# Gate and value of two gated layers as seven block products in place of eight

**Profile.** One profiled execution on the slowest core, in us unless ns is written; L12 is line 12 of the kernel. 1 busy time (PEld: TensorE's weight loads), 2 busy tenths in 40 slices (PEclk: granted clock), 3 DMA queues, 4 the chain that ended last, 5 costly groups with the idle time before them and its releaser, 6 DMA issues.

```text
span 1043.2 us, 14288 instructions
## 1 busy us (share of the span) xinstructions
PE 1024.4 (98%) x5766; PEld 896.8 (86%) x5766; DVE 344.1 (33%) x636; ACT 312.6 (30%) x856; POOL 128.8 (12%) x79
## 2 busy tenths in 40 slices
PE   7999979999999999999999999999999999999998
PEld 5888858888888888899999888888888888999998
DVE  4899931113111311221221322242223222323322
ACT  5898853322111211211233421121112112212211
POOL 4233255420000000000025420000000000000000
PEclk8999989999999999999999999999999999999999
DMA  4444524202000200020043410020002000200000
GB/s 187 140 141 163 207 86 170 96 27 81 1 1 0 71 0 0 0 71 1 22 160 130 141 51 1 1 81 1 1 1 71 0 0 0 71 1 1 32 1 31
DMA packets 21163, 58.35 MB, mean 56 GB/s; under 512 B 1536, under 2 KB 5632, under 8 KB 21120
## 3 DMA queue, kind: packets, MB, share of 16 engines
q1 hardware_dynamic: 21120, 57.75, 16.1%
HBM read 43.59 MB, written 14.16 MB: 55 GB/s over the span
## 4 chain that ended last, share of the span: by engine, by line
PE 92%; DVE 3%; ACT 2%; issue 1%; POOL 1%; DMA 0%; DVEq 0%; SPq 0%; ACTq 0%
PE ps L822 19%; PE ps L823 19%; PE ps L824 19%; PE ps L841 9%; PE ps L842 9%; PE ps L843 9%; ACT p_loc L342 1%; PE ps L747 1%; PE ps L669 1%; PE ps L703 1%; PE ps L733 1%; DVE top L484 1%; PE ps L663 1%; POOL x_lo L326 1%; PE ps L690 0%
## 5 line engine op out<-in xcount | busy, mean ns | idle before, releaser
L822 PE MATMUL ps<-x_hi,w_slot 128*128 128x512 f32 (+1 forms) x952 | 350.0, 368 | 1.8 <-DVE x_lo L581 1.8
L824 PE MATMUL ps<-x_hi,w_slot 128*128 128x512 f32 (+1 forms) x952 | 350.0, 368 | 0.0
L823 PE MATMUL ps<-x_lo,w_slot 128*128 128x512 f32 (+1 forms) x952 | 349.9, 368 | 0.0
L625 DVE TENSOR_TENSOR prod<-ps,sig 128x512 f32<-128x512 f32 (+1 forms) x120 | 76.6, 638 | 380.3 <-PE ps L824 365.7
L822 PEld LDWEIGHTS ps<-x_hi,w_slot 128*128 128x128 f32 x952 | 179.2, 188 | 24.8 <-DVE x_lo L581 2.2
L824 PEld LDWEIGHTS ps<-x_hi,w_slot 128*128 128x128 f32 x952 | 179.1, 188 | 22.4
L823 PEld LDWEIGHTS ps<-x_lo,w_slot 128*128 128x128 f32 x952 | 179.1, 188 | 22.0
L841 PE MATMUL ps<-h_hi,w_slot 128*128 128x512 f32 (+1 forms) x480 | 176.4, 368 | 0.0
L843 PE MATMUL ps<-h_hi,w_slot 128*128 128x512 f32 (+1 forms) x480 | 176.2, 367 | 0.0
L842 PE MATMUL ps<-h_lo,w_slot 128*128 128x512 f32 (+1 forms) x480 | 176.2, 367 | 0.0
L430 ACT ACTIVATE sig<-ps 128x512 f32<-128x512 f32 (+1 forms) x120 | 66.7, 555 | 361.0 <-PE ps L824 357.9
(11 more groups left out here) (76 smaller groups left out, 597.0 us busy)
## 6 DMA issues: line engine op xcount, KB each, us to landing
w_raw<-in_weights SPq DMA_DIRECT2D x24, 768.0 KB, 4.3
qk_in<-in_qk_t SPq DMA_DIRECT2D x16, 576.0 KB, 4.3
x_raw<-activations SPq DMA_DIRECT2D x6, 1024.0 KB, 7.0
vw_in<-in_v_win SPq DMA_DIRECT2D x16, 320.0 KB, 3.2
activations<-x_out SPq DMA_DIRECT2D x16, 288.0 KB, 2.1
activations<-y_out SPq DMA_DIRECT2D x3, 1024.0 KB, 5.1
x_raw<-activations SPq DMA_DIRECT2D x4, 768.0 KB, 6.7
out<-y_out SPq DMA_DIRECT2D x3, 1024.0 KB, 5.1
```

The source lines that it names most:

```text
L625: nc.vector.tensor_tensor(prod[:, f % 2, 0:n], value, sig[:, 0:n], ALU.mult).then_inc(prod_done, 1)
L822: nc.tensor.matmul(ps[:, bank, 0:n], w[:, 0, :], x_hi[:, c, 0:n], start=(c == 0), stop=False)
L823: nc.tensor.matmul(ps[:, bank, 0:n], w[:, 0, :], x_lo[:, c, 0:n], start=False, stop=False)
L824: last = nc.tensor.matmul(ps[:, bank, 0:n], w[:, 1, :], x_hi[:, c, 0:n], start=False, stop=(c == DC - 1))
```

**Starting point.**

| what | value |
|---|---|
| time, median of 3 runs | 1043.9 us (1040.52 to 1045.59) |
| time of the profiled execution, and its span | 1045.01 us, 1043.2 us |
| mean granted clock of TensorE | 0.990 |
| TensorE busy | 1024.4 us, 98%, 5766 matmuls |
| VectorE busy | 344.1 us, 33%, 636 instructions |
| ScalarE busy | 312.6 us, 30% |
| GpSimd busy | 128.8 us, 12% |
| DMA queue of the loads and stores | 57.75 MB, 16.1% of 16 engines |
| chain that ended last | TensorE 92%, VectorE 3%, ScalarE 2% |

**Computes.**

```python
def reference(**kwargs):          # 4 batches, 8 heads, 576 positions, head size 64
    attn_out = _attn_ref(q, k, v)   # attention over means of 4 positions, each row repeated 4 times,
                                    # plus attention within |i - j| < 4
    x = np.ascontiguousarray(attn_out.transpose(0, 2, 1, 3)).reshape(B * S, H * D)   # 2304 x 512
    x = _moe_ref(x=x, **moe_kwargs)
    return _moe2_ref(x=x, **moe2_kwargs)

def _moe_ref(x, w_gate, w_val, w_out):      # 512 x 1536, 512 x 1536, 1536 x 512
    gate = 1.0 / (1.0 + np.exp(-(x @ w_gate)))
    val = x @ w_val
    return (gate * val @ w_out).astype(np.float32)

def _moe2_ref(x, w_gate, w_val, w_out):
    g = x @ w_gate
    silu = g * (1.0 / (1.0 + np.exp(-g)))
    val = x @ w_val
    return (silu * val @ w_out).astype(np.float32)
```

**Change tried.** Each layer now has three passes of 768 tokens, taken as two halves of 384 (six passes in all, 72 steps of one block of 128 hidden features). In a step the weights form a 2 by 2 block matrix (value and gate, by halves of the model dimension) and the activations another (halves of the model dimension, by halves of the tokens). Their product is formed by seven block products of 6 matmuls each instead of eight. The sums of blocks of the activations are made once per pass, the sums of blocks of the weights in the first pass of each layer (a "fresh" pass), by GpSimd. The prepared weight blocks are then stored to DRAM, and the other two passes of the layer load them from there, 1.84 MB of gate and value blocks and 0.52 MB of output blocks per step. VectorE reads the seven products out of PSUM and adds them up into gate and value in SBUF; the sigmoid is written to two PSUM banks. The output products of two hidden blocks are added in PSUM and then by VectorE to a sum in SBUF. All steps are written out, with no loop around the matmuls of the layers.

The diff, cut (`...` marks what is left out):

```diff
-EARLY_W = 4
+LAYERS = 2
+HALF = 384
+PAIR = 2 * HALF
+PASSES = TOKENS // PAIR
+LAST_PASS = LAYERS * PASSES - 1
+STEPS = LAYERS * PASSES * FB
+A11, A12, A22, S3, S2, S4, S1 = range(7)
+B11, B21, B22, T1, T3, T4, T2 = range(7)
+MATS = 7
+P1, P6, P7, P5, P2, P3, P4 = range(7)
+FACTORS = ((A11, B11), (S2, T2), (S3, T3), (S1, T1), (A12, B21), (S4, B22), (A22, T4))
+PLACE_A21, PLACE_A11, PLACE_A12, PLACE_A22 = range(4)
+B_ORDER = (B11, B21, B22, T1, T3, T2, T4)
+B_PLACE = {B11: (0, 0), B21: (1, 0), B22: (1, 1), T1: (0, 0), T3: (0, 1), T2: (1, 1), T4: (1, 0)}
+HI_AT = {1: 0, 2: 1, 3: 2, 6: 3, 7: 4, 8: 5, 9: 6}
+SUMS_AT = 4
+MAT_BANKS = 4
+ROT_BANKS = (4, 5)
+SIG_BANK = 6
+RING = 4
+END_BANKS = (4, 5, 0, 1, 2, 3, 4, 5)
...
+def fresh(F):
+    return F // FB % PASSES == 0
...
+            def reload_a(F):
+                n = nth(F)
+                sp.wait_ge(mat_done[P4], F - 1)
+                sp.wait_ge(a_stored[F % 2], 16 * (n // FB + 1) * (FB // 2))
+                sp.dma_start(a_mat[:, F % 2].rearrange("p s a c n -> p (s a c n)").bitcast(F32), a_kept[n // FB, n % FB]
+                             ).then_inc(a_loaded[F % 2], 16)
...
+            for F in range(STEPS):
+                p, f = F // FB, F % FB
+                if f == 0 and p < LAST_PASS:
+                    load_x(p + 1)
+                if F + 1 < STEPS and not fresh(F + 1):
+                    reload_a(F + 1)
+                if not fresh(F):
...
+                if p > 0 and f in (1, 2):
+                    store_y(p - 1, 2 * f - 1)
+                if p > 0 and f < 2:
+                    store_y(p - 1, 2 * f)
+                if fresh(F):
+                    if nth(F) + 2 < LAYERS * FB:
+                        load_o(nth(F) + 2)
+                    keep_o(F)
+                if F + 1 < STEPS and fresh(F + 1):
+                    keep_a(F + 1)
...
+            def split_a(F):
+                n, raw, mat = nth(F), a_raw[:, nth(F) % 2], a_mat[:, F % 2]
+                pool.wait_ge(a_hi, n + 1)
+                nc.gpsimd.tensor_tensor(mat[:, 1, 0:3].rearrange("p a c n -> p (a c n)"),
+                                        raw[:, 1:4].rearrange("p a c n -> p (a c n)"),
+                                        mat[:, 0, 0:3].rearrange("p a c n -> p (a c n)").bitcast(F32),
+                                        ALU.subtract).then_inc(a_lo, 1)
+            def sum_s(F):
+                n, raw = nth(F), a_raw[:, nth(F) % 2].rearrange("p a c n -> p a (c n)")
+                pool.wait_ge(a_lo, n + 1)
+                nc.gpsimd.tensor_tensor(raw[:, PLACE_A22], raw[:, PLACE_A21], raw[:, PLACE_A22], ALU.add).then_inc(s_sum, 1)
+                pool.wait_ge(s_sum, 4 * n + 1)
+                nc.gpsimd.tensor_tensor(raw[:, PLACE_A21], raw[:, PLACE_A11], raw[:, PLACE_A21], ALU.subtract).then_inc(s_sum, 1)
+                pool.wait_ge(s_sum, 4 * n + 2)
+                nc.gpsimd.tensor_tensor(raw[:, PLACE_A11], raw[:, PLACE_A22], raw[:, PLACE_A11], ALU.subtract).then_inc(s_sum, 1)
+                pool.wait_ge(s_sum, 4 * n + 3)
+                nc.gpsimd.tensor_tensor(raw[:, PLACE_A12], raw[:, PLACE_A12], raw[:, PLACE_A11], ALU.subtract).then_inc(s_sum, 1)
+            def split_s(F):
+                n, raw, mat = nth(F), a_raw[:, nth(F) % 2], a_mat[:, F % 2]
+                pool.wait_ge(s_hi, n + 1)
+                nc.gpsimd.tensor_tensor(mat[:, 1, 3:MATS].rearrange("p a c n -> p (a c n)"),
+                                        raw.rearrange("p a c n -> p (a c n)"),
+                                        mat[:, 0, 3:MATS].rearrange("p a c n -> p (a c n)").bitcast(F32),
+                                        ALU.subtract).then_inc(s_lo, 1)
...
+            def sums_t(p):
+                pool.wait_ge(b_lo, MATS * p + 3)
+                x11, x12, x21, x22 = (x_raw[:, k, :, HALF * t:HALF * (t + 1)] for k in range(2) for t in range(2))
+                nc.gpsimd.tensor_tensor(x11, x12, x11, ALU.subtract).then_inc(t_sum, 1)
+                pool.wait_ge(t_sum, 4 * p + 1)
+                nc.gpsimd.tensor_tensor(x12, x22, x12, ALU.subtract).then_inc(t_sum, 1)
+                pool.wait_ge(t_sum, 4 * p + 2)
+                nc.gpsimd.tensor_tensor(x22, x22, x11, ALU.subtract).then_inc(t_sum, 1)
+                pool.wait_ge(t_sum, 4 * p + 3)
+                nc.gpsimd.tensor_tensor(x21, x21, x22, ALU.subtract).then_inc(t_sum, 1)
...
+            for n in range(3):
+                split_b(0, n)
+            pool_qk(ROUNDS - 1, 3)
+            split_a(0)
+            sum_s(0)
+            sums_t(0)
+            split_s(0)
+            for n in range(3, MATS):
+                split_b(0, n)
+            for F in range(STEPS):
+                p, f = F // FB, F % FB
+                early = F + 1 < STEPS and fresh(F + 1)
+                if early:
+                    split_a(F + 1)
+                    sum_s(F + 1)
+                if fresh(F):
+                    split_o(F)
+                if f == SUMS_AT and p < LAST_PASS:
+                    sums_t(p + 1)
+                if early:
+                    split_s(F + 1)
...
+            for u in range(11, UNITS - 1):
+                unit(u, u % 2)
+                if u == 11:
+                    split_a(0)
+                    for n in range(3):
+                        split_b(0, n)
+                if u == 14:
+                    split_s(0)
+                    split_b(0, 3)
+                    split_b(0, 4)
...
+            def keep_p1(F):
+                act_e.wait_ge(mat_done[P1], F + 1)
+                if F > 0:
+                    act_e.wait_ge(gate_done, 2 * F - 1)
+                nc.scalar.activation(p1[:], ps[:, MATS * F % MAT_BANKS, 0:HALF], ACT.Copy).then_inc(p1_kept, 1)
+            def block_f(F):
+                p, f = F // FB, F % FB
+                early = F + 1 < STEPS and fresh(F + 1)
+                keep_p1(F)
+                if F == 0:
+                    take_rest(UNITS - 1)
+                if early:
+                    split_a(F + 1)
+                if fresh(F):
+                    split_o(F)
+                if f in HI_AT and p < LAST_PASS:
+                    split_b(p + 1, HI_AT[f])
+                if early:
...
+                    act_e.wait_ge(h_lo_done, F)
+                nc.scalar.activation(both, gate[:], ACT.Sigmoid).then_inc(sig_done, 1)
+                act_e.wait_ge(prod_done, F + 1)
+                if F == 0:
+                    for par in range(2):
+                        act_e.wait_ge(x_stored[par], 16 * UNITS // 2)
+                if F >= RING:
+                    act_e.wait_ge(y_done, 4 * (F - 2))
+                nc.scalar.activation(h_mat[:, F % RING, 0].rearrange("p (a t) -> p a t", a=2), both,
...
+            def block_f(F):
+                p, f, silu = F // FB, F % FB, F >= FB * PASSES
+                if F > 0:
+                    split_h(F - 1)
+                dve.wait_ge(mat_done[P6], F + 1)
+                dve.wait_ge(p1_kept, F + 1)
+                if F > 0:
+                    dve.wait_ge(u4_done, F)
+                nc.vector.tensor_tensor(u2[:], mat(F, P6), p1[:], ALU.add).then_inc(u2_done, 1)
+                dve.wait_ge(mat_done[P7], F + 1)
+                dve.wait_ge(u2_done, F + 1)
+                if F > 0:
+                    dve.wait_ge(value_done, 2 * F)
+                nc.vector.tensor_tensor(u3[:], mat(F, P7), u2[:], ALU.add).then_inc(u3_done, 1)
+                if F == 0:
+                    copy_pooled(UNITS - 1)
+                    combine(UNITS - 1, UNITS // 2 - 1, 1)
+                add_y(F, 0)
+                dve.wait_ge(mat_done[P5], F + 1)
+                dve.wait_ge(u3_done, F + 1)
+                if F > 0:
+                    dve.wait_ge(prod_done, F)
+                    dve.wait_ge(gate_done, 2 * F)
+                nc.vector.tensor_tensor(value[:, 1], mat(F, P5), u3[:], ALU.add).then_inc(value_done, 1)
+                nc.vector.tensor_tensor(u4[:], mat(F, P5), u2[:], ALU.add).then_inc(u4_done, 1)
+                dve.wait_ge(mat_done[P2], F + 1)
+                if F > 0:
+                    dve.wait_ge(silu_done if silu and F > FB * PASSES else sig_done,
+                                F - FB * PASSES if silu and F > FB * PASSES else F)
+                nc.vector.tensor_tensor(gate[:, 0], mat(F, P2), p1[:], ALU.add).then_inc(gate_done, 1)
+                add_y(F, 1)
+                dve.wait_ge(mat_done[P3], F + 1)
+                dve.wait_ge(u4_done, F + 1)
+                nc.vector.tensor_tensor(gate[:, 1], mat(F, P3), u4[:], ALU.add).then_inc(gate_done, 1)
+                if f in HI_AT and p < LAST_PASS:
+                    split_b(p + 1, HI_AT[f])
+                add_y(F, 2)
+                dve.wait_ge(sig_done, F + 1)
+                if silu:
+                    nc.vector.tensor_tensor(both, both, gate[:], ALU.mult).then_inc(silu_done, 1)
+                    dve.wait_ge(silu_done, F - FB * PASSES + 1)
+                dve.wait_ge(mat_done[P4], F + 1)
```

(217 more changed lines are left out.)

381 lines of the change are left out of this document (136 added, 245 removed).

**Predicted.** TensorE was taken to bound both layers: 1044 - 64 (products) + 10 (hidden blocks) + 10 (activation sums) + 5 (start) + 8 (tail and contention) = 1013 us. Predicted 1014 us, range 992 to 1046.

**Outcome.** The kernel now needs 1.2% less time.

The kernel after takes 1031.79 us (1027.71 to 1033.88, 4 runs) against 1043.21 us: 0.9879 of the time before, with a 95% interval of 0.9852 to 0.9906. That is a gain of about 11 us, clear of the noise, where 30 were forecast. The profiled execution took 1033.88 us, with a span of 1032.0 us.

What follows compares the result with a forecast made beforehand.

Steps and rivals of the forecast that it cites:

- waits for hidden blocks: In the layers' steps: VectorE, with little slack after the silu, makes hidden blocks late, some 10 us.
- sums of the activations' blocks, two passes: Fresh passes: GpSimd's 7 us of sums ahead of the last weight split stall TensorE about 5 us in each of two.
- start: Start of the layers: all seven activation blocks are needed before the first product, about 5 us more.
- contention and tail, all that is left: Whole kernel: tail and contention add perhaps 8 us.
- The gain of the products: TensorE in the layers: 72 steps of 66 matmuls at 0.173 us take 822 us, not 887, about 64 us less.
- VectorE with little slack: In each step of the layers: VectorE is busy 8.7 to 9.6 us of 11.4, which fits.
- The reloads: Loading 2.36 MB of kept weights per step takes at most 13 us, with almost a step of lead.
- The way to a slower kernel that the prediction named: Reloads or the VectorE, ScalarE and PSUM chain stretch every step 1.2 us, 86 us in all, to about 1065; slower 0.16.

Runs made afterwards that it cites:

- GpSimd's filler: Kernel before, plus GpSimd subtracting a block of zeros from itself from the attention's 15th unit on, in the first pass's instruction widths: 1052.42 us against 1044.88 us, 1.0075 times.

**Why the prediction was right in direction and wrong in size.**

The forecast was 1014 us (992 to 1046), faster with 0.8. The time lay in the range and on the forecast side, but the gain was 11 us where 30 were forecast. The forecast took 64 us off for the products and put 33 us on top for losses; the traces have 63.6 and 52.5 us.

| term of the forecast | forecast, us | measured, us |
|---|---|---|
| waits for hidden blocks | 10 | 1.5 |
| sums of the activations' blocks, two passes | 10 | 18.3 |
| start | 5 | 24.2 |
| contention and tail, all that is left | 8 | 8.5 |

**The gain of the products: right.** 4752 matmuls, all 384 wide, at 0.173 us were to take 822 us. From 330 to 600 us 1560 matmuls take 270 us in the trace after, 0.173 us each, so the work of the layers shrank by 64 us.

**VectorE with little slack, 10 us of waits for hidden blocks: the load was right, the waits were not there.** VectorE went from 344 to 755 us of busy time, and its instructions keep the durations that were forecast (0.56 us at 384, 0.96 at 768). In the layers TensorE waited for it once, for 1.5 us. By the code, a sum is wanted only when its PSUM bank comes round again, four products later, and a hidden block only in the step after its own, behind three products; the prediction gave no working for the 10 us. That this term came out too high made up for 8.5 us of the others: without it the forecast would have been 1004 us, further off. This was luck.

**The reloads: right.** They landed in 7.4 us (median) inside steps of 11.4, and beside 218 GB/s the matmuls kept their pace. Only the first two loads of a layer, behind stores and the load of x, took 11.9 to 14.0 us; TensorE waited 0.9 and 0.4 us for them in the first layer and 2.5 us in the second, where the step behind takes 15.7 us. The way to a slower kernel that the prediction named, every step longer by 1.2 us, did not come about.

**The sums of the activations' blocks, 5 us in each of two passes: the mechanism was right, the size was not.** Four sums of 1.9 us one after another stood ahead of the last weight split of the step, and the two steps took 20.0 and 21.1 us in place of 11.4, 18 us in all and not 10. With the four sums spread over four steps and placed behind the split the kernel took 1014.3 us and both steps 11.4 to 11.5 us. The forecast put the sums at 7 us and the stall at 5 of them; they took 7.5 us, and TensorE waited 6.1 and 7.1 us, so the steps had less slack than the 2 us taken off. It also left out what follows the wait: TensorE's granted clock fell to 0.5 while it stood, for 6.8 us in one pass and 10.2 in the other, and its matmuls then started 0.32 us apart in place of 0.173.

**The start, 5 us: this is the step that failed.** Measured, the first product came 15.8 us later and 8.4 us more were lost in the 36 us behind it, 24 us in all. The prediction looked for the cost of preparing the first pass in the wait of the first product for its seven activation blocks. That wait was not there: in the trace after the last block is ready at 153.1 us and the first product starts at 153.9, right behind the attention's matmuls. It was the attention that ended late, because the preparation ran inside it, and for that the prediction had no term. VectorE is in the loop of each attention unit, and its instructions with two inputs in SBUF stand while an instruction of GpSimd runs: in the last units a product of 116x244 took 1410 ns on average in place of 413.

Giving the kernel before this work of GpSimd alone made it slower by 7.5 us (1.0075 times, 1.0046 to 1.0103) and its attention by 8.0 us: about 4 us while VectorE was held at full clock, and as much again in the slow stretch of TensorE (granted clock 0.5) right behind it. Moving GpSimd's work behind the attention in the kernel after, with 2.7 us of ScalarE's rounding, brought the result of the 15th of 16 attention units from 155.1 to 142.6 us, and the units took 11 us less. The remaining 5 us of the attention's delay stay with 3.1 us of ScalarE's rounding between two units: 2.9 us of it stand on the chain that ended last, and the matmuls behind ran at half the clock. As a whole that kernel was slower, 1047.5 us in one run, since the first product then waited 25.1 us for the blocks.

The Trainium skill says under "SBUF — State Buffer", section "Who interferes with whom": a VectorE instruction with two SBUF inputs shares a read port with a GpSimd instruction that reads SBUF, the later one is held for the whole instruction, and `tensor_reduce` never contends. The traces agree on all three: an 8-element product with two SBUF inputs ended 0.02 us after GpSimd's instruction, 1.26 us after its own start, and the maximum over 976 elements took 1.16 us with and without GpSimd. The same section of the Trainium skill says that a VectorE instruction with at most one SBUF input, outside the modes that use both ports, does not contend, and so tells why VectorE's sums in the layers did not suffer: each of them has one input in PSUM, and they took 0.56 us whether GpSimd ran or not.

So the main cause of the measured outcome is this: seven products in place of eight took 64 us off TensorE, and the preparation of the blocks, placed where others wait for it, gave some 42 us of that back. 18 us went by the four sums in one step. 16 us went in the attention, 8 to 11 of them by GpSimd's work, which holds VectorE, with the slow stretch of TensorE behind it, and the rest with ScalarE's rounding. 8 us went in the first steps of the layers, where the third step's weights were also loaded late; with that load issued earlier the kernel took 1027.3 us, a gain of about 5 us that is uncertain by 3. With the sums spread and the load early, and the attention as it is, it took 1010.4 us.

What stays open: how the 9.4 us that were lost in the rest of the layers are shared between fresh steps of 12.2 us in the second layer and the begin of the reloads, which were only read from the trace; whether spreading the sums or placing them behind the split was what helped, since one edit did both; and whether the clock fell in the attention because TensorE stood waiting, which only the order in the traces suggests.

**What to carry to other kernels.**

Idle time of GpSimd is not free where VectorE has instructions with two inputs in SBUF on the critical path: count for each the rest of GpSimd's running instruction. But moving such work out of the way pays only if nobody then waits for it: behind the attention it cost more than it gave. Work that is made ahead belongs behind the piece that is wanted next, in portions that fit the slack of one step: the same four sums cost 18 us in one lump ahead of that piece, and nothing spread over four steps behind it. And price a wait of TensorE with the slow stretch that can come after it.

**What the runs showed of the hardware.**

- The hold goes both ways. In a fresh step of the second layer, VectorE's two-input instruction is first held by GpSimd (1.77 us where it takes 0.95 alone), and then GpSimd's split stretches (3.10 us where it takes 2.34 alone). Timeline of the kernel after:

```profile
688.67 1.29 POOL L433 TENSOR_TENSOR o_mat<-o_raw,o_mat 128x512 fp32r<-128x512 f32 x1
...
689.01 1.77 DVE L751 TENSOR_TENSOR b_mat<-x_raw,b_mat 128x768 fp32r<-128x768 f32 x1
...
689.92 3.10 POOL L424 TENSOR_TENSOR a_mat<-a_raw,a_mat 128x1024 fp32r<-128x1024 f32 x1
...
693.08 0.44 PE L1019 MATMUL ps<-b_mat,a_mat 128*128 128x384 f32 x1 [0.42 <-POOL a_mat L424]
```

- The cost of a held VectorE does not end with the hold. In the kernel before with GpSimd's filler, TensorE had idle time from 110 to 121 us beside the held VectorE (8.3 us busy of 11), and from 121.0 to 131.2 us its granted clock was 0.5. The unit with the held VectorE took 11.8 us in place of 7.5, and the next, at the half clock, 11.9 in place of 7.7.
- The matmul pace of 0.173 us at 384 columns did not change with the DMA traffic: 24 GB/s on average from 440 to 520 us before, 218 GB/s from 330 to 600 us after.
